# Two small loads on one shared semaphore, and prefetches issued without waits, at the start of a three-stage kernel

**Trace summary.** How to read it: one execution, slowest core, us unless ns; L and a number is a source line. 1 busy time by engine, 2 the same in 40 slices (tenths; PEclk the granted TensorE clock), 3 DMA queues, 4 the chain that set the end, 5 groups by cost and what they waited for, 6 DMA issues and landing times. The chain is left out here.

```text
span 1170.2 us, 23738 instructions
## 1 busy us (share of the span) xinstructions
PE 946.1 (81%) x10039; PEld 789.4 (67%) x10040; DVE 441.6 (38%) x808; ACT 281.7 (24%) x527; POOL 85.8 (7%) x113
## 2 busy tenths in 40 slices
PE   2068218985889972799999929999999999999997
PEld 1068218875888972355555518888888888888886
DVE  6833772369265126121111215542232222322322
ACT  2123003331233230111111124521323223223221
POOL 2111100120001001111122200000000000000000
PEclk9998557766688876799999969999999999999999
DMA  8033202322022125534544110010020010100101
GB/s 202 18 96 84 68 1 78 84 62 56 16 74 81 44 100 214 214 141 147 196 174 148 33 61 28 1 28 27 1 54 1 1 54 0 27 0 0 28 1 27
DMA packets 26164, 78.06 MB, mean 67 GB/s; under 512 B 4224, under 2 KB 16640, under 8 KB 23648
## 3 DMA queue, kind: packets, MB, share of 16 engines
q1 hardware_dynamic: 23904, 70.12, 19.0%
q0 software_dynamic: 2176, 6.69, 1.8%
HBM read 59.49 MB, written 17.30 MB: 66 GB/s over the span
## 5 line engine op out<-in xcount | busy, mean ns | idle before, releaser
L1215 PE MATMUL pg<-xT,wg 128*128 128x512 f32 x648 | 164.7, 398 | 1.8 <-DVE xT L1147 1.8
L1199 PE MATMUL po<-wo,hh 128*128 128x384 f32 x864 | 163.7, 338 | 0.1
L1215 PE MATMUL pv<-xT,wv 128*128 128x512 f32 x648 | 158.7, 390 | 0.0
L1199 PEld LDWEIGHTS po<-wo,hh 128*128 128x128 f32 x864 | 153.1, 188 | 5.6 <-DVE hh L1159 0.4
L1215 PEld LDWEIGHTS pv<-xT,wv 128*128 128x128 f32 x648 | 121.8, 188 | 25.9
L1215 PEld LDWEIGHTS pg<-xT,wg 128*128 128x128 f32 x648 | 121.2, 190 | 26.3 <-DVE xT L1147 3.0
L1157 DVE TENSOR_TENSOR hf<-pv,sil 128x512 f32<-128x512 f32 x72 | 49.8, 692 | 226.7 <-PE pv L1215 200.9
L943 PE MATMUL ph<-w1s,xgT 128*128 x192 | 87.8, 609 | 3.2 <-issue 3.2
L448 PE MATMUL pzx<-T,Q 32*32 32x32 f32 x768 | 16.6, 203 | 87.6 <-DVE T L366 53.2
L961 PE MATMUL py<-w2s,hT 128*128 x256 | 85.2, 487 | 0.0
L1106 ACT CAST hh<-hf 128x512 fp32r<-128x512 f32 x72 | 44.7, 621 | 151.5 <-DVE hf L1157 151.5
(11 more groups left out here) (183 smaller groups left out, 1056.9 us busy)
## 6 DMA issues: line engine op xcount, KB each, us to landing
w1s<-in_w SPq DMA_DIRECT2D x8, 1536.0 KB, 6.4
w2s<-in_w SPq DMA_DIRECT2D x8, 1536.0 KB, 10.2
kT<-in_kT SPq DMA_DIRECT2D x24, 192.0 KB, 5.5
ktok<-in_ktok SPq DMA_DIRECT2D x12, 384.0 KB, 7.2
qT<-in_qT SPq DMA_DIRECT2D x24, 192.0 KB, 3.7
vt<-in_vtok SPq DMA_DIRECT2D x12, 384.0 KB, 5.1
x_gather<-xs SPq DMA_DIRECT2D x24, 192.0 KB, 1.9
x_next<-xs SPq DMA_DIRECT2D x24, 192.0 KB, 2.1
```

What stands on the lines that cost most here:

```text
L1199: ins = nc.tensor.matmul(po[j][:, 0:DM], a[:, j * 128:(j + 1) * 128], w[:, f, :], start=(f == 0 and n == 0), stop=(f == K2 - 1 and n == 2))
L1215: ins = nc.tensor.matmul(ps[:], a[:, k, c], x[:, k, :], start=(k == 0 and n == 0), stop=(k == KD - 1 and n == 2))
```

**Timings so far.**

- time, median of 3: 1176.22 us (1171.97 to 1177.81)
- the profiled execution's own time: 1171.97 us
- its span in the profile: 1170.2 us
- PE busy: 946.1 us (81%)
- DVE busy: 441.6 us (38%)
- granted TensorE clock, 0 to 100 us: 1.00
- granted TensorE clock, 100 to 200 us: 0.62 to 0.63
- DMA rate, 2.5 us to 17.5 us, in slices of 2.5 us: 216, 246, 253, 250, 225, 238 GB/s
- beta, 96 KB; wr, 13.5 KB: 2.0 and 1.8 us from issue to landing

**Task.**

```python
def _attn_ref(q, k, v, beta):
    k_n = k / (np.linalg.norm(k, axis=-1, keepdims=True) + 1e-06)
    state = np.zeros((B, H, D, D), dtype=np.float32)
    for t in range(S):
        kt, vt, bt = (k_n[:, :, t], v[:, :, t], beta[:, :, t, None])
        y[:, :, t] = np.einsum('bhd,bhde->bhe', q[:, :, t], state)
        v_old = np.einsum('bhde,bhd->bhe', state, kt)
        state = state + bt[:, :, :, None] * np.einsum('bhd,bhe->bhde', kt, vt - v_old)
    return y

# next layer, routing of each token
skip_score = x @ w_skip
logits = xc @ w_gate
```

**Change tried.** The semaphores `s_beta` and `s_wr` become one, `s_small`, and both who waited for either now wait for 32, that is for both transfers. The load of `wr` loses its wait for the fourth reduction, and stands behind key chunks 0 to 5 and query/value chunk 0. The load of `beta` is issued behind key chunk 0. Query/value chunk 2 and key chunks 6 and 7 are issued without the wait for the first inverse.

```diff
-        s_beta = sem("s_beta")
-        s_wr = sem("s_wr")
+        s_small = sem("s_small")
...
-            sp.dma_start(beta[:], beta_d).then_inc(s_beta, 16)
-            for c in range(4):
+            load_k(0)
+            sp.dma_start(beta[:], beta_d).then_inc(s_small, 16)
+            load_k(1)
+            for c in range(2, 6):
                 load_k(c)
             load_qv(0)
-            sp.wait_ge(s_red, 4)
-            sp.dma_start(wr[:], wroute_d).then_inc(s_wr, 16)
-            load_k(4)
-            load_k(5)
+            sp.dma_start(wr[:], wroute_d).then_inc(s_small, 16)
             load_qv(1)
-            sp.wait_ge(s_inv, 1)
             load_qv(2)
             load_k(6)
             load_k(7)
...
             v.memset(pzx[:], 0.0).then_inc(s_zero, 1)
             dve.wait_ge(s_zero, 1)
-            dve.wait_ge(s_beta, 16)
+            dve.wait_ge(s_small, 32)
             norm(0)
             norm(1)
...
-            pe.wait_ge(s_wr, 16)
+            pe.wait_ge(s_small, 32)
             z_part(0)
```

**Predicted.** The opening was taken to be bound by the loads and VectorE, whose first norm now waits for the routing weights. 13.1 us late minus 2.5 us given back made 10.6 us more, for 1186.8 us, range 1179 to 1194.

**After the run.** Run time went up by 0.95%.

| | before | after |
|---|---|---|
| time, median of 8 runs each | 1174.56 us (1170.61 to 1177.81) | 1185.9 us (1180.83 to 1189.83) |
| ratio, 95% interval | | 1.0095 (1.0069 to 1.012) |
| profiled execution, its own time | 1171.97 us | 1180.28 us |
| its span | 1170.2 us | 1178.5 us |
| DVE starts its first `norm` | 11.72 us | 24.69 us |

The kernel became slower by 0.95%, 11.2 us by the ratio (8.1 to 14.1 by its interval).

What follows compares the result with a forecast made beforehand.

Steps and rivals of the forecast that it cites:

- The queue: Loads before the first norm: served in order, so the routing weights behind seven chunks land near 27.4 us.
- The strongest way to the other side: Opening loads: the small load overtakes the bulk, lands near 14 us; earlier keys and freed masks return 3 us; time 1176.
- The size at the first `z_part`: First forward substitution on TensorE: starts 10.6 us later, from 13.1 - 2.5.
- The delay of the first scaled product: VectorE's opening: norm starts 15.7 us late, saved key waits leave the first Gram scaling 13.1 us late.
- The give-back behind it: VectorE's third norm: two small operations of 1.44 and 1.45 us beside GpSimd's masks fall near 0.2, 2.5 us less.
- Slack: VectorE's opening: 15.7 us late start, but keys are then all there, so the first scaling is 13 us late.
- The chunks loaded earlier: Query chunk 2, keys 6 and 7: TensorE and VectorE were not waiting for them, so they give nothing.

**Why the prediction was right, and which of its terms were off.**

**The main cause, shown.** The kernel became 0.95% slower because VectorE, which waited for beta ahead of its first work on the keys, was made to wait for the routing weights too, and these stood in the DMA queue behind seven chunks of 0.79 MB. The weights (13.5 KB) landed at 24.6 us, and VectorE started its first norm at 24.69 instead of 11.72. With the semaphores split again and nothing else undone, VectorE started at 11.72 with the weights just as late, and the kernel took 0.999 of the time before (0.9958 to 1.0021). With the shared semaphore kept and the weights issued right behind beta they landed by 6.4 us, and the ratio was 0.9982 (0.9956 to 1.0009). So neither the shared semaphore alone nor the loads without waits cost the time. It is the shared wait together with the weights' place behind seven chunks.

**The queue.** The prediction took the queue to be served in order, and so the small load to be no quicker than the bulk ahead of it. The runs agree: the same 13.5 KB took from issue to landing 1.8 us with next to nothing ahead of them, 3.7 us behind key chunk 0 and beta, 8.9 us behind four key chunks and 13.3 us behind seven chunks. The strongest way to the other side, a small load that overtakes, didn't happen. The Trainium skill, "DMA: Bandwidth & Descriptors", section "Queues, rings and completion order", says that each DMA engine takes the descriptors of a ring in order while completion over all engines isn't strictly first in, first out. The traces agree: no chunk and no small load was whole before one issued ahead of it, yet before the change the first part of key chunk 1 had landed at 6.94 us and the last of key chunk 0 only at 8.70.

**The size at the first `z_part`.** Forecast 10.6 us, measured 76.82 - 66.17 = 10.65. That agreement hides two terms that were off and cancelled (and the forecast time of 1186.8 us counted from 1176.22, the median of three runs; that of all eight is 1174.56):

- The delay of the first scaled product was put at 13.1 us and was 34.99 - 23.23 = 11.76. The weights were to land at 27.4 us: five chunks at 20.75 as before, and two more at 245 GB/s in 6.4 (which is 27.2). They landed at 24.6. The two chunks took 6.2 us, but by the landing signals in the trace the first five were there at 18.4 us, not 20.7. So the start was 2.7 us earlier than forecast, and the mis-sized part is the landing of the first five. The stretch from there to the first product was put at 8.6 to 9.0 us (which ends at 36.4, not 36.7) and took 34.99 - 24.69 = 10.30, because the first query/value chunk had landed at 24.3 us and the second at 27.4: GpSimd went from its masks straight to two multiplications of the values (31.91 to 34.82), and VectorE's small operations stood beside them. With the weights behind key chunk 3, where the first such multiplication came only after the first product, the same stretch took 7.70 us (15.89 to 23.59).
- The give-back behind it was put at 2.5 us, two small operations of 1.4 us that would take 0.2. It was 15.11 - 14.00 = 1.11 us (first product to first transposition, 23.23 to 38.34 before, 34.99 to 48.99 after). This is the term that was mis-sized most, by more than half: the transposition also needs ScalarE's copies of `Q`. In the trace of before, with VectorE's third norm from 32.57 on and the transposition at 38.34,

```profile
34.66 2.51 ACT L253 COPY Q<-Q 32x512 f32<-32x512 f32 x4
...
38.34 1.89 DVE L346 STREAM_TRANSPOSE W<-Q 128x1024 f32<-128x1024 f32 x1
```

  the copies ended at 34.66 + 2.51 = 37.17, so no more than 1.17 us could be won there. After the change they ended at 46.45 + 2.52 = 48.97, and the transposition started at 48.99: nearly all of it was won. One of the small operations still took 1.50 us, beside a third multiplication of the values. With SyncE's wait for the first inverse put back, none of those behind the third norm was held up (0.18 to 0.35 us each), VectorE then idled 1.30 us for exactly these copies, and the stretch was 13.98 instead of 14.00 us.

13.1 - 2.5 = 10.6 and 11.76 - 1.11 = 10.65: the cause was forecast rightly, but that the total fits so well is luck.

**How long one small operation takes beside GpSimd.** The same 128x32 operation took 0.18 us alone and up to 1.94 us beside a mask. Its end lies at that of the GpSimd instruction, 30.05 + 1.94 = 31.99 against 28.19 + 3.76 = 31.95, which speaks for a wait and not for slower work. The reductions were not touched: two took 1.81 us at 24.69, with GpSimd idle, and two took 1.81 us at 27.95, beside a mask. The Trainium skill, "SBUF — State Buffer", section "SBUF: two separate sides", describes an exclusive lock on a port pair that VectorE and GpSimd share, held for a whole instruction. The ends in the trace agree: the operations at 32.41 and 33.47 end at 33.43 and 34.87 too, where GpSimd's two multiplications end (33.35 and 34.82).

**Slack.** The prediction counted only what the wait exceeded the waits for keys, 13.1 us of 15.7; it was 11.76 of 12.97. With the weights behind key chunk 3, VectorE started 4.17 us later than before, and the first `z_part` still came 0.77 us earlier (65.40 against 66.17), ratio 1.0002 (0.9972 to 1.0031). Part of that came from keys that landed sooner than before: against the kernel with two semaphores, which has the same quick loads, the late start of 4.17 us cost 2.39 us at the first `z_part`.

**The prefetches.** The chunks loaded earlier were said to give nothing, and up to the first `z_part` they gave nothing. With two semaphores, key chunk 0 ahead of beta and the prefetches kept, the first `z_part` came 3.16 us earlier than before, but 3.25 us stood there at the first scaled product already (19.98 against 23.23), which needs none of those chunks. They come mostly from the first four key chunks: ScalarE started on chunk 0 at 5.79 instead of 8.77 us and on chunk 3 at 16.04 instead of 18.65. The forecast time had no term for these sooner keys. The whole kernel took 0.999 of the time before (0.9958 to 1.0021). Whether the 3 us reach the end is open: the interval holds both.

**From the first `z_part` to the end.** The delay was carried to the end, as far as the interval tells: 10.65 us at the first `z_part`, 11.2 us (8.1 to 14.1) by the ratio. In single traces the recurrence from first to last `z_part` took 340.5 to 347.1 us over the six kernels, while the mean granted clock of windows of 50 to 110 us between 100 and 410 us lay at 0.50 to 0.82 (0.50 is the lower of its two levels, 1.2 GHz, all the window long; the others are mixtures of it with 2.4 GHz). In that spread a few us can't be followed in one trace.

**What to carry to other kernels.**

A wait on a semaphore shared by several loads lasts until the last of them, so ask for each waiter which load it doesn't need, and where that one stands in the queue: here a 13.5 KB load landed only when the 5.6 MB ahead of it had. Issue small loads first, or give them a semaphore of their own; either one took the loss away here. When work is delayed, subtract the waits it would have had anyway, and for each gain look for the other producer that the next step needs.

**What was not expected of the hardware.**

With the 96 KB of beta issued behind key chunk 0 instead of ahead of it, ScalarE could start on that chunk at 5.96 us instead of 8.77, though its last transfer was issued only 0.46 us earlier (1.74 against 2.20). The trace holds 16 signals for each transfer as its parts land. Before, 14 of that transfer's came from 5.91 to 7.12 us and the last two at 8.60 and 8.70; on chunks 1 and 2 too the last two came some 1.5 us behind the others (11.94 and 11.96 after 10.39, 15.23 and 15.30 after 13.69). After, all 16 came from 5.47 to 5.88. The queue also moved more: by the lists of 1 us slices of the first 40 us (GB/s), before and then after,

```profile
GB/s 0 18 220 256 170 338 178 216 298 217 208 272 243 221 244 267 221 219 174 47 3 38 266 164 255 306 216 297 272 214 257 100 3 0 0 0 0 0 0 0
```

```profile
GB/s 0 33 266 180 279 369 192 203 384 193 201 389 197 201 365 221 204 382 204 216 367 207 222 326 232 221 363 216 223 364 219 225 346 218 250 89 0 0 0 16
```

the stretch from 2 to 18 us has a mean of 237 GB/s before and 264 after, and 267 with SyncE's wait for the first inverse put back. The depth of the queue doesn't explain it: up to 8.6 us SyncE issues transfers of the same sizes one behind the other in both kernels, beta's place excepted, and the mean from 2 to 9 us is already 239 against 268 GB/s. All five traces with beta behind key chunk 0 have that chunk whole at 5.6 to 6.0 us, the one trace with beta ahead of it at 8.7. No run moved beta alone, so it isn't shown that its place is the cause, nor why two of the sixteen parts came late.
